# A new pipeline for the attention stage: softmax rows scaled four steps behind the scores, query and key transposes in one batch

**Profiler page.** The page is one execution under the profiler, slowest core; times in us unless marked ns, Lnnn a source line. Parts: engine busy times, 40 slices in busy tenths (PEclk is TensorE's granted clock), DMA queues, the critical chain, the costliest instruction groups (busy, mean ns, idle before and its releaser), DMA issues.

```text
span 1151.9 us, 18091 instructions
## 1 busy us (share of the span) xinstructions
PE 1022.0 (89%) x5815; PEld 799.3 (69%) x5816; DVE 469.6 (41%) x1271; ACT 329.7 (29%) x862; POOL 340.8 (30%) x514
## 2 busy tenths in 40 slices
PE   3898988889830499999999999799999999999998
PEld 2556665556520388888788887598888888888887
DVE  3665656566443345445444454452212112121111
ACT  1655655566502413222231000451111111111110
POOL 2635453544206646554664000442001000000000
PEclk9999989999955699999999999799999999999999
DMA  5234534353707745454553133501002001100100
GB/s 135 70 84 106 122 69 115 76 127 82 283 13 262 237 138 171 154 165 130 167 172 112 38 125 117 187 1 55 1 1 73 1 1 43 31 1 0 38 1 36
DMA packets 112691, 107.65 MB, mean 93 GB/s; under 512 B 63134, under 2 KB 73670, under 8 KB 112622
## 3 DMA queue, kind: packets, MB, share of 16 engines
q1 hardware_dynamic: 91278, 63.39, 19.0%
q10 hardware_dynamic: 18432, 33.56, 9.7%
q0 software_dynamic: 2912, 9.81, 2.6%
HBM read 77.97 MB, written 23.52 MB: 88 GB/s over the span
## 4 chain that ended last, share of the span: by engine, by line
PE 64%; POOL 2%; DMA 1%; DVE 1%; issue 1%; ACT 0%; POOLq 0%
PE ps_hm L1373 18%; PE ps_ym L1389 13%; PE ps_h L1071 12%; PE ps_y L1086 12%; PE ps_z L1389 4%; PE ps_t L1107 2%; POOL xs_dram L783 2%; PE ps_z L1092 2%; PE ps_x L1055 1%; PE ps_ut L1359 1%; PE ps_u L1350 0%; DMA xs<-xs_dram 0%; DMA xs_dram<-x_rows,slot_tok 0%; DMA x<-ys_dram,slot_flat 0%; DVE x L1255 0%
## 5 line engine op out<-in xcount | busy, mean ns | idle before, releaser
L1273 DVE SCALAR_TENSOR_TENSOR hT_lo<-ps_hm,hT_hi 128x512 fp32r<-128x512 f32 (+1 forms) x80 | 51.1, 638 | 254.5 <-ACT hT_hi L1328 254.5
L230 POOL TENSOR_SCALAR bias<-cum_bc,cum_i 128x128 f32<-128x128 f32 (+4 forms) x160 | 91.8, 574 | 139.5 <-issue 128.6
L1328 ACT ACTIVATE hT_hi<-ps_hm 128x512 fp32r<-128x512 f32 (+1 forms) x80 | 44.4, 556 | 299.8 <-PE ps_hm L1373 299.7
L1373 PE MATMUL ps_hm<-uT_hi,wa_hi 128*128 128x512 f32 (+1 forms) x320 | 120.6, 377 | 1.4 <-DVE uT_lo L1247 1.4
L1373 PE MATMUL ps_hm<-uT_hi,wa_lo 128*128 128x512 f32 (+1 forms) x320 | 119.7, 374 | 0.0
L1373 PE MATMUL ps_hm<-uT_lo,wa_hi 128*128 128x512 f32 (+1 forms) x320 | 119.6, 374 | 0.0
L256 ACT ACTIVATE probs<-probs,negmax 128x128 f32<-128x128 f32 (+4 forms) x160 | 95.4, 598 | 30.4 <-DVE negmax L326 21.8
L1195 POOL DMA_INDIRECT x<-ys_dram,slot_flat x18 | 17.1, 949 | 293.7 <-DMA out_y<-x 184.8
L1071 PE MATMUL ps_h<-xwa_hi,xT_hi 128*128 x200 | 90.5, 453 | 4.4 <-issue 4.4
L326 DVE CUSTOM_DVE_ANT_0 probs<-bias,ps_s 128x128 f32<-128x128 f32 (+4 forms) x160 | 78.4, 524 | 31.1 <-PE ps_s L467 22.2
L884 POOL TENSOR_TENSOR xwa_lo<-xw_raw,xwa_hi 128x512 fp32r<-128x512 f32 x56 | 71.5, 1290 | 57.8 <-ACT xwa_hi L925 57.3
(11 more groups left out here) (192 smaller groups left out, 1924.5 us busy)
## 6 DMA issues: line engine op xcount, KB each, us to landing
xw_raw<-in_w ACTq DMA_DIRECT2D x128, 256.0 KB, 3.1
cum_bc<-cum_dram SPq DMA_DIRECT2D x32, 288.0 KB, 4.3
xs_dram<-zero SPq DMA_DIRECT2D x1, 6900.0 KB, 24.1
xs<-xs_dram SPq DMA_DIRECT2D x25, 276.0 KB, 3.7
ys_dram<-ys SPq DMA_DIRECT2D x25, 256.0 KB, 2.3
x_rows<-x_pair SPq DMA_DIRECT2D x16, 320.0 KB, 5.3
out_y<-x SPq DMA_DIRECT2D x18, 256.0 KB, 2.2
q_raw<-in_q SPq DMA_DIRECT2D x32, 128.0 KB, 4.2
```

The source lines that it names most:

```text
L230: nc.gpsimd.tensor_scalar(bias[h][0:r, DOFF[t]:DOFF[t] + w], cum_bc[n][0:r, h, 0:w], -1.0, cum_i[n][0:r, t, h:h + 1], ALU.mult, ALU.add).t ...
L1273: nc.vector.scalar_tensor_tensor(hT_lo[g % RING][:, 0:w], ps_h[g % 2][:, 0:w], 0.0, hT_hi[g % RING][:, 0:w], ALU.max, ALU.subtract).then_i ...
L1328: nc.scalar.activation(hT_hi[g % RING][:, 0:w], ps_h[g % 2][:, 0:w], ACT.Relu).then_inc(h_hi_done, 1)
L1373: ins = nc.tensor.matmul(ps_h[g % 2][:, 0:w], wp[:, c, P * m:P * (m + 1)], up[:, c, 0:w], start=(j == 0), stop=(j == len(products) - 1))
```

**Starting point.**

| | before |
|---|---|
| measured time, median | 1154.62 us |
| the profiled execution's own time | 1153.81 us |
| its span | 1151.9 us |
| TensorE matmuls busy | 1022.0 us (89%) |
| VectorE busy | 469.6 us (41%) |
| ScalarE busy | 329.7 us (29%) |
| GpSimd busy | 340.8 us (30%) |
| mean granted TensorE clock | 0.953 |
| attention: first scores to last logits | 20.52 us to 320.04 us |
| routing and scatter, until the experts' first matmul | 320.5 us to 385.5 us |

**Reference program.**

```python
s_pos = np.maximum(s, 0.0)
cum = np.cumsum(s_pos, axis=-1)
bias = -(cum[:, :, :, None] - cum[:, :, None, :])
scores = np.where(causal, -1000000000.0, scale * q @ k.T + np.minimum(bias, 0.0))
attn = softmax(scores)                   # 576 x 576 for each of 32 heads
x = (attn @ v), heads side by side       # 4 x 576 x 512
logits = x @ w_gate; local_gate = sigmoid(x @ w_local)
# each token: the expert of its largest logit, or the expert of the token before it
out = p[e] * (relu(x @ w1[e]) @ w2[e])   # 8 experts, 512 -> 1024 -> 512
u = out + (U, V mixing over positions)
result = u + relu(u @ w_ch1) @ w_ch2     # 512 -> 2048 -> 512
```

**Patch.** The attention function is rewritten around one step counter `g` that every engine walks.

- PSUM: scores have two double banks, transposed probabilities one double bank, the product with the values (`ps_v`) and the rows that are transposed back (`ps_r`) a bank each. The bank `ps_m` is gone; its users move to `ps_s` (queries and keys, 512 columns) and `ps_r` (their last 64 rows, the logits).
- Order on TensorE in a step: scores of `g`, (at the fourth tile) all transposes of the next pair's queries and keys, probability transposes of `g - 2`, values of `g - 3`, rows of `g - 4`, (at the fifth tile) the logits of the pair before.
- The fifth tile of both heads of a pair lies in one 128-row tile: one bias addition, one exponential, five transposes in place of ten.
- Logits are computed from the unnormalised `oT` with the gate weights split by head and are scaled afterwards by the row sums; `x_transposes` and `x_evict` are gone.
- Loads: queries and keys of the first pair are issued ahead of the cumulative sums, each tensor's load waits only for its own buffer, the copies of `U` go by DMA. GpSimd masks the fifth tile by adding a mask.

```diff
-T_LAG, V_LAG = 2, 3
+T_LAG, V_LAG, O_LAG, L_LAG = 2, 3, 4, 5
+SLOT_OF = [1, 0, 1, 0, 0]
+QK_SLOT = 1
...
-    ps_s = [[bank(f"ps_s{n}_{h}") for h in range(2)] for n in range(2)]
-    ps_pT = [bank(f"ps_pT{h}") for h in range(2)]
-    ps_o = bank("ps_o")
-    ps_m = bank("ps_m")
+    ps_s = [banks(f"ps_s{n}", 2) for n in range(2)]
+    ps_p = banks("ps_p", 2)
+    ps_v, ps_r = banks("ps_v", 1), banks("ps_r", 1)
...
+            def load_qk(i):
+                if i >= 2:
+                    sp.wait_ge(qk_ps, 2 * (i - 1))
+                    sp.wait_ge(qk_end_ps, i - 1)
+                load(q_raw[i % 2], q_pair, i, qk_in[i % 2])
+                load(k_raw[i % 2], k_pair, i, qk_in[i % 2])
+            def load_cum(i):
+                if i >= 2:
+                    sp.wait_ge(bias_done, 2 * NT * (i - 1))
                 for h in range(2):
+            def load_v(i):
+                if i >= 2:
+                    sp.wait_ge(v_ps, NT * (i - 1))
+                load(v_raw[i % 2], v_pair, i, v_in[i % 2])
...
+            load_qk(0)
...
+            load_cum(0)
+            load_qk(1)
+            load_v(0)
+            load_cum(1)
+            load_v(1)
+            for i in range(PAIRS):
+                if i + 2 < PAIRS:
+                    load_qk(i + 2)
+                    load_cum(i + 2)
...
+                    load_v(i + 1)
...
+                if i:
+                    store(i - 1)
...
+            for g in range(TILES + V_LAG):
+                if T_LAG <= g < TILES + T_LAG:
+                    evict_probs(*divmod(g - T_LAG, NT))
+                if g >= V_LAG:
+                    evict_values(*divmod(g - V_LAG, NT))
+                if g < TILES:
+                    exp(*divmod(g, NT))
 
         @block.vector
...
-            def bias_tail(i, par, h):
-                t, r = NT - 1, LAST
-                dve.wait_ge(misc_ps, tail_use(i) + 1)
-                dve.wait_ge(first_done, 2 * i + h + 1)
-                nc.vector.tensor_tensor_reduce(
-                    out=probs[h][t][0:r, BANK:SEQ], in0=bias[h][0:r, DOFF[t] + BANK:DOFF[t] + SEQ],
-                    in1=ps_m[0:r, (SEQ - BANK) * h:(SEQ - BANK) * (h + 1)],
-                    scale=1.0, scalar=first_min[0:r, h:h + 1], op0=ALU.add, op1=ALU.min,
-                    accum_out=negmax[0:r, par, t, h:h + 1]).then_inc(biased, 1)
...
+                    nc.vector.tensor_tensor_reduce(
+                        out=out[:, :], in0=b[:, :], in1=ps_s[SLOT_OF[t]][:, BANK * h:BANK * h + KEYS[t]], scale=1.0, scalar=BIG,
+                        op0=ALU.add, op1=ALU.min, accum_out=negmax[:, i % 2, t, h:h + 1]).then_inc(biased, 1)
+            def evict_qk(i):
+                n = i % 2
+                dve.wait_ge(qk_ps, 2 * i + 1)
+                nc.vector.tensor_scalar(qT[n][:, 0:FULL], ps_s[QK_SLOT][:, 0:BANK], -HD ** -0.5, None, ALU.mult).then_inc(qk_out, 1)
+                dve.wait_ge(qk_end_ps, i + 1)
+                nc.vector.tensor_scalar(qT[n][:, FULL:SEQ], ps_r[:, 0:LAST], -HD ** -0.5, None, ALU.mult)
+                nc.vector.tensor_copy(kT[n][:, FULL:SEQ], ps_r[:, LAST:2 * LAST]).then_inc(qk_end_out, 1)
+                dve.wait_ge(qk_ps, 2 * i + 2)
+                nc.vector.tensor_copy(kT[n][:, 0:FULL], ps_s[QK_SLOT][:, BANK:2 * BANK]).then_inc(qk_out, 1)
...
+            for g in range(TILES + L_LAG):
+                i, t = divmod(g, NT)
+                if g < TILES:
+                    scores_with_bias(i, t)
+                    if t == 3 and i + 1 < PAIRS:
+                        evict_qk(i + 1)
+                if O_LAG <= g < TILES + O_LAG:
+                    scale_rows(*divmod(g - O_LAG, NT))
+                if t == END and i >= 1:
+                    add_logits(i - 1)
 
...
-            def x_evict(i, step):
-
-                dve.wait_ge(misc_ps, x_use(i + 1) + step + 1)
-                if step == 0:
-                    ins = nc.vector.tensor_copy(xT[:, 0:BANK], ps_m[:, :])
-                else:
-                    ins = nc.vector.tensor_copy(xT[:, BANK:SEQ], ps_m[:, 0:LAST])
-                ins.then_inc(misc_out, 1)
...
-            def x_transposes(i, par, tail=False):
-
-                pe.wait_ge(misc_out, x_use(i + 1) + tail)
-                if not tail:
-                    pe.wait_ge(normed, NT * (i + 1))
-                if tail:
-                    ins = nc.tensor.transpose(ps_m[:, 0:LAST], x_pair[par][0:LAST, NT - 1, :], ident[0:LAST, 0:LAST])
-                else:
-                    for t in range(NT - 1):
-                        ins = nc.tensor.transpose(ps_m[:, 128 * t:128 * (t + 1)], x_pair[par][:, t, :], ident[:, :])
-                ins.then_inc(misc_ps, 1)
...
+            def turn_qk(i):
+                n = i % 2
+                pe.wait_ge(qk_in[n], 96 * (i // 2 + 1))
+                if i:
+                    pe.wait_ge(biased, nth(i - 1, 2, 1))
+                for m, src in enumerate((q_raw[n], k_raw[n])):
+                    for t in range(END):
+                        ins = nc.tensor.transpose(ps_s[QK_SLOT][:, BANK * m + P * t:BANK * m + P * (t + 1)], src[:, t, :], ident)
+                    ins.then_inc(qk_ps, 1)
+                if i >= 2:
+                    pe.wait_ge(normed, NT * (i - 2) + END)
+                for m, src in enumerate((q_raw[n], k_raw[n])):
+                    ins = nc.tensor.transpose(ps_r[:, LAST * m:LAST * (m + 1)], src[0:LAST, END, :], ident[0:LAST, 0:LAST])
+                ins.then_inc(qk_end_ps, 1)
+            def scores(i, t):
+                n, ps = i % 2, ps_s[SLOT_OF[t]]
+                if t == 0:
+                    pe.wait_ge(qk_out, 2 * (i + 1))
+                elif t == 1 and i:
+                    pe.wait_ge(biased, nth(i - 1, END, 0))
+                elif t >= 2:
+                    pe.wait_ge(biased, nth(i, t - 2 if t < END else 3, 1))
+                head = [slice(HD * h, HD * (h + 1)) for h in range(2)]
+                if t < END:
+                    for h in range(2):
+                        nc.tensor.matmul(ps[:, BANK * h:BANK * h + KEYS[t]], qT[n][head[h], P * t:P * (t + 1)], kT[n][head[h], 0:KEYS[t]],
+                                         start=True, stop=True).then_inc(scores_done, 1)
+                else:
+                    pe.wait_ge(qk_end_out, i + 1)
+                    for h in range(2):
+                        nc.tensor.matmul(ps[head[h], 0:BANK], qT[n][head[h], FULL:SEQ], kT[n][head[h], 0:BANK], start=True, stop=True)
+                    for h in range(2):
+                        nc.tensor.matmul(ps[head[h], BANK:SEQ], qT[n][head[h], FULL:SEQ], kT[n][head[h], BANK:SEQ],
+                                         start=True, stop=True).then_inc(scores_done, 1)
...
+            def turn_probs(i, t):
+                for h in rows_of(t):
+                    pe.wait_ge(exp_done, nth(i, t, h))
+                    if t == END:
+                        pe.wait_ge(p_out, nth(i, END - 1, 1))
+                    elif t:
+                        pe.wait_ge(p_out, nth(i, t - 1, h))
+                    elif i:
+                        pe.wait_ge(p_out, nth(i - 1, END, 0))
+                    src = probs_end if t == END else probs[h][t]
                     for j in range(t + 1):
                         kr = ROWS[j]
...
+                        ins = nc.tensor.transpose(ps_p[0:kr, BANK * h + P * j:BANK * h + P * (j + 1)], src[:, P * j:P * j + kr], ident)
+                    ins.then_inc(p_ps, 1)
...
+            def weighted_values(i, t):
+                g, r = NT * i + t, ROWS[t]
                 if t == 0:
...
+                    pe.wait_ge(v_in[i % 2], 48 * (i // 2 + 1))
+                if g:
+                    pe.wait_ge(v_out, g)
+                else:
...
+            for g in range(TILES + L_LAG):
+                i, t = divmod(g, NT)
+                if g < TILES:
+                    scores(i, t)
+                    if t == 3 and i + 1 < PAIRS:
+                        turn_qk(i + 1)
+                if T_LAG <= g < TILES + T_LAG:
+                    turn_probs(*divmod(g - T_LAG, NT))
+                if V_LAG <= g < TILES + V_LAG:
+                    weighted_values(*divmod(g - V_LAG, NT))
+                if O_LAG <= g < TILES + O_LAG:
+                    output_rows(*divmod(g - O_LAG, NT))
+                if t == END and i >= 1:
+                    part_logits(i - 1)
```

More of the change, by code:

```diff
@@ L35, with rows_of, nth @@
 KEEP_AT = -1.5 * 2.0 ** -23
-QK_STEPS = [0, 1, 2]
-X_STEP = 3
-T_LAG, V_LAG = 2, 3
-USES = 7
 def later(i):
     return not isinstance(i, int) or i > 0
[L50 to L72, removed]
+T_LAG, V_LAG, O_LAG, L_LAG = 2, 3, 4, 5
+TILES = PAIRS * NT
+SLOT_OF = [1, 0, 1, 0, 0]
+QK_SLOT = 1
+def rows_of(t):
+    return (0,) if t == NT - 1 else (0, 1)
+def nth(i, t, h):
+    return (2 * NT - 1) * i + 2 * t + h + 1
 def attention(nc, ctx, q, k, v, s, U, w_gates, cum_dram, x_rows, logits, ident, xs_dram, xs_zeroed):
@@ L127, in attention @@
[L127 to L140, removed]
```

(171 more changed lines are left out.)

350 lines of the change are left out of this document (92 added, 258 removed).

**Effect.** Run time went down by 4.1%.

| | before | after |
|---|---|---|
| measured time, median of 4 runs each | 1156.69 us | 1108.38 us |
| ratio, with its 95% interval | | 0.959 (0.9541 to 0.9639) |
| the profiled execution's own time | 1153.81 us | 1107.89 us |
| its span | 1151.9 us | 1106.1 us |
| TensorE matmuls busy | 1022.0 us | 1008.0 us |

The kernel became 48.3 us faster, and the spans of the two profiled executions differ by 45.8 us. Of these, 45.0 us lie ahead of routing: the later stages take the time they took.

What follows compares the result with a forecast made beforehand. TensorE's work plus waits bound attention: 16.25 - 0.93 - 0.2 + 0.7 = 15.8 us a pair in place of 18.5. Sixteen pairs save 43 us, the start 5: 1154.6 - 43 - 5 = 1106 us, range 1086 to 1126.

Steps and rivals of the forecast that it cites:

- The wait for the keys' load: Attention: transposes of the next queries waited 1.4 us a pair for the keys; loads asked a pair earlier make this vanish.
- The removed work: TensorE in attention: dropped transposes of finished rows save 0.93 us a pair, fewer fifth-tile probability transposes perhaps another 0.2.
- Idle time left: TensorE in attention: 0.7 us of idle time a pair remains in all.
- the wait ahead of the logits: TensorE, once a pair: logits wait for the division of the row transposed just ahead, a new wait of about 0.6 us.
- The start and the end: First bias begins about 5 us earlier, with only queries and keys loaded ahead of the sums; the end of attention stays.
- The mean of the pairs: Attention: a pair takes 15.8 us in place of 18.5, so 16 pairs save 43 us.
- The step that failed: TensorE in attention: product with the values no longer waits for VectorE's division, having its own bank; no separate size given.

**Why the prediction was right, and where steps of it were not.**

The prediction was 1106 us (1086 to 1126), and the kernel took 1108.38 us, ratio 0.959 to the one before. The main cause of the gain is the earlier issue of the queries' and keys' loads, which ended TensorE's wait for the keys: made alone in the kernel before, it gave 21.3 us (1154.77 to 1133.45 us). Everything else but the order of a step (start, removed work, PSUM layout, the fifth tile) gave 15.6 us (to 1117.86 us, the kernel after with the old order), and the new order of a step 9.5 us more (to 1108.38 us). In all, TensorE waits less and does less for each pair of heads: fourteen pairs took 16.00 us each, with 0.59 us of idle time, where they had taken 18.27 with 2.04.

- **The wait for the keys' load.** The prediction put it at 1.4 us a pair, about 23 us in all, and expected it to vanish. With the earlier issue of queries and keys in the kernel before, the time fell from 1154.77 to 1133.45 us, 21.3 us, and the wait was gone. That the size fits is in part luck: over fourteen pairs idle time fell by 13.8 us only, since other waits grew, and 7.7 us came from TensorE's clock, which no longer fell to the lower level behind the wait. The prediction had no term for either.
- **The removed work.** The transposes of the finished rows were counted at 0.93 us a pair. With five dead transposes of the same shapes put back into the kernel after it took 1123.98 us, 15.6 us more; a steady pair became 0.79 us longer, and the rest of the 15.6 is in part clock. So the term was a little too large. The sum around it came right by two errors that cancel. It began with 16.25 us of work, from a stretch of 18.5 us with 151 matmuls, where a pair of before at full clock has 146 and 15.7 us; and it took off 1.13 us, with 0.2 for the fifth tile, where the pair lost 15.7 - 15.1 = 0.6. The forecast was 15.12 us of work, and 15.09 was measured. No run has the fifth tile alone.
- **Idle time left.** 0.7 us a pair was allowed, 0.58 measured; the wait ahead of the logits was put at 0.6 and lasts 0.5.
- **The start and the end.** About 5 us was expected at the start, and the first bias came 5.9 us earlier. The end, expected to stay, became 1.5 us shorter from the last division to routing; the transposes and copies that stood there ahead of the last logits are gone.
- **The mean of the pairs.** 43 us was expected from 16 pairs. From the first bias addition to the last division it was 293.6 - 256.05 = 37.5 us. The steady pair was right, 15.8 us forecast and 15.67 measured, but the saving for each pair was put too high, at 2.7 us: the pair of before took 18.27 us on average and not 18.5, and the one after 16.00, as three of its fourteen ran partly at half the clock (1.56 us each). Fourteen pairs saved 255.75 - 224.04 = 31.7 us, and filling and draining another 5.8. With the start and the end it makes 5.9 + 37.5 + 1.5 = 45.0 us in the profiled runs, after rounding.
- **The step that failed.** The prediction said that the product with the values would wait less because it has a PSUM bank of its own and needs no longer wait for VectorE's division. With the old order of a step in the kernel after, it took 1117.3 us with that wait and 1117.86 us without it, so in that order the bank is worth nothing; whether it is needed in the new order was not run. The order of the pieces, with the rows four steps back in place of three, is worth 9 us, and the prediction did not price it: it kept TensorE's list of work and left out in what order ScalarE serves it.

What the order does follows from three runs. In the old order ScalarE computes a step's exponentials before it copies the transposed probabilities, and TensorE waits for the copy: 8.2 + 5.4 us from 50 to 250 us. A pair then takes 16.73 us with the old work (15.68 us busy, the kernel before with the new loads) and 16.40 with the reduced work (14.81 us busy, the kernel after with the old order). So in the old order 0.87 us less work bought 0.33 us, though these two kernels differ in their layout of PSUM as well. In the new order ScalarE copies first, and five transposes put back cost all of their 0.78 us of busy time. Adding up work and waits, as the prediction did, is shown to be right only there, and the change brought that order with it.

The two engines' orders also belong together. With ScalarE's old order alone the kernel took 1158.43 us, with TensorE's old order alone 1225.91 us. In the first, ScalarE waited up to 2.5 us for a product, and in the wait looked at, finished transposes lay ready for the last 0.85 us; in the second, it waited up to 4.9 us for transposes, and the product lay ready for the last 1.1 us. About half of the second's loss is TensorE's clock, at a mean of 0.79: busy time grew by 4.4 of the 8.2 us that a pair took more. The Trainium skill, TensorE: Matmul & The Clock Gate, section on the array's architectural detail, states that ScalarE's queue is strictly first in, first out; the two traces agree, as in none of them does a later copy pass the waiting one.

**What to carry to other kernels.**

Before you credit a wait to the producer that the profile names, ask what would end it next: where several things are waited for, another can end the wait just behind the one named, and taking that one away then gives nothing (1117.3 and 1117.86 us here). When two engines pass buffers back and forth in fixed orders, write both lists side by side and let the consumer's list follow the order in which the producer finishes; change them together or not at all. And look for a queue that stands at a wait while a transfer behind it has its buffer free: moving that transfer ahead gave 21 us of the 48 here for a few lines.

**What the runs showed of the hardware that was not expected.**

TensorE's clock fell to half in the kernel after while TensorE was busy nearly all the time around it. Steady pairs are alike to 0.01 us, but three of the fourteen, every sixth, took 17.23 us. They fall to the lower clock at the same place, right behind their first scores, which start at 42.52, 138.09 and 233.65 us. Stretches of the kernel after, the third at the same place in the next pair:

```profile
136.00:138.50 2.50, 2.02 (x19) 1.60 (x15) 0.59 (x3) 1.17 (x4) 1.82 (x4) 1.00 1.02 240
138.50:142.00 3.50, 3.50 (x23) 2.83 (x21) 0.85 (x7) 1.21 (x3) 1.32 (x4) 0.51 0.44 97
...
155.74:159.20 3.46, 3.46 (x34) 2.47 (x32) 2.17 (x13) 2.12 (x7) 1.43 (x5) 1.00 0.47 105
```

The granted clock of 0.51 is the lower of the two levels, 1.2 GHz, almost throughout. TensorE's timeline there:

```profile
136.90 1.26 PE L430 MATMUL ps_r<-wg_split,oT 128*128 128x18 f32 x10 [0.48 <-ACT oT L241]
138.09 0.49 PE L370 MATMUL ps_s<-kT,qT 64*128 64x128 f32 x4
138.51 1.93 PE L392 MATMUL ps_p<-ident,probs 128*128 128x128 f32 x8
140.37 1.55 PE L408 MATMUL ps_v<-pT,v_raw 128*64 128x128 f32 x12
```

The eight transposes take 1.93 us in place of 1.09, the twelve products 1.55 in place of 0.88. Ahead of the fall stand only 0.48 us of idle time, ten narrow matmuls of 18 columns and the shortest scores of the pair, as in every other pair; what singles these three out no row shows. Nor is it the amount of idle time: with the old order put back, without the wait for the division, a pair had 1.6 us of it, and in the kernel before with the new loads 1.05 us, and in both the granted clock was 1.00 in all fourteen pairs. In the kernel before, a fall (granted clock 0.53 from 204.80 to 208.00 us) came right behind the 2.14 us wait for the keys. The Trainium skill, TensorE: Matmul & The Clock Gate, section on what is actually happening, lists the lower clock as that of an idle engine. The fall behind the load wait is in line with that. The three falls in the kernel after come behind 0.5 us of idle time at most, and there the measurement decides.

The profile can name the wrong one of two things waited for: it puts the wait ahead of the logits on ScalarE's copy (ACT oT), but the logits of the pair before need only a copy that ScalarE made two steps earlier, and the division of the row transposed just ahead of them. The timeline of the kernel after, of the same place in a later pair:

```profile
263.51 0.27 ACT L241 COPY oT<-ps_v 128x128 f32<-128x128 f32 x1
...
263.82 0.29 DVE L288 TENSOR_TENSOR x_pair<-ps_r,rsum 128x128 f32<-128x128 f32 x1 [0.64 <-PE ps_r L423]
...
264.21 0.26 PE L430 MATMUL ps_r<-wg_split,oT 128*128 128x18 f32 x1 [0.49 <-ACT oT L241]
```

The matmul starts at 264.21 us, 0.10 us after VectorE's division ends at 264.11, and 0.43 us after the copy's end.
